# A broadcast load placed after the loads of chunk 1's attention, and a small copy placed after the first network

### Which function is being tuned?

```python
# retention attention, one (batch, head) state of 64x64 per head, 768 steps
for t in range(S):
    state = gamma * state + einsum('bhd,bhe->bhde', k[:, :, t], v[:, :, t])
    y[:, :, t] = scale * einsum('bhd,bhde->bhe', q[:, :, t], state)
x = y.transpose(0, 2, 1, 3).reshape(3072, 512)
# first network: 512 -> 2048 -> 512
h = x @ w_in
x = (maximum(h, 0) + alpha * minimum(h, 0)) @ w_out
# router: cosine similarity with 8 expert vectors
xn = x / (norm(x) + 1e-6); en = expert_emb / (norm(expert_emb) + 1e-6)
logits = xn @ en.T / tau
expert_idx = argmax(logits, axis=1); gate_w = softmax(logits)[expert_idx]
# each token goes through its own expert: 512 -> 1024 -> 512
out[mask] = gate_w[mask] * (maximum(x[mask] @ w1[e], 0) @ w2[e])
```

### What was edited?

The spread of the expert vectors, and the load of padding rows behind it, are issued after the loads of head pair 1 in chunk 1's turn instead of ahead of `load_v(1, 3)`. VectorE's wait for the spread and for the eighth vector moves from the first dot product of the router to the end of chunk 1's attention, ahead of the second network. The copy of the token numbers, with its wait for the constants, moves from ahead of the first network to behind its rows. The temperature `tau` and the second part of the masks each get a semaphore of their own.

```diff
-    s_vs_first, s_q_first, s_wlo_pool, s_zero = ...
+    s_vs_first, s_q_first, s_wlo_pool, s_zero, s_tau, s_masks_rest = ...
@@ sync
             load_v(0, 0)
-            sp.dma_start(C[:, QD + P:MASKS], consts[:, QD + P:MASKS]).then_inc(s_masks, 16)
+            sp.dma_start(C[:, QD + P:MASKS], consts[:, QD + P:MASKS]).then_inc(s_masks_rest, 16)
...
-            sp.dma_start(tau_in[0:1, :], tau[:, :]).then_inc(s_small, 16)
+            sp.dma_start(tau_in[0:1, :], tau[:, :]).then_inc(s_tau, 16)
@@ sync, def chunk(c, ...)
                     if hp == 0:
                         load_qk(c, 2)
                         load_qk(c, 3)
-                        if isinstance(c, int) and c == 1:
-                            spread_en()
                         load_v(c, 3)
                     if hp < 2 and following:
                         load_k(c, hp + 2)
...
                         load_v(c + 1, hp % 3)
                     if hp < 2 and following:
                         load_qk(c + 1, hp)
+                    if hp == 1 and isinstance(c, int) and c == 1:
+                        spread_en()
@@ tensor, after mlp(0)
             pe.wait_ge(s_const, due(s_const, 16))
-            pe.wait_ge(s_small, due(s_small, 32))
+            pe.wait_ge(s_tau, due(s_tau, 16))
@@ vector, def dots(c, first, count)
                     dve.wait_ge(s_xeA, due(s_xeA, 2 * c + 2))
-                    if isinstance(c, int) and c == 0:
-                        dve.wait_ge(s_en_all, due(s_en_all, 16))
-                        dve.wait_ge(s_en_last, due(s_en_last, 1))
@@ vector
             dve.wait_ge(s_whi, due(s_whi, 2))
+            mlp(0)
+            rows_out(0)
             dve.wait_ge(s_const, due(s_const, 16))
             ve.tensor_copy(token, token0)
-            mlp(0)
-            rows_out(0)
             dve.wait_ge(s_emb, due(s_emb, 1))
             ve.tensor_copy(enT, EMB_ps)
             ve.reciprocal(tau_sb[:, :], TAU_ps).then_inc(s_ent, 1)
 
             attention(1)
+            dve.wait_ge(s_en_all, due(s_en_all, 16))
+            dve.wait_ge(s_en_last, due(s_en_last, 1))
@@ gpsimd
-            pool.wait_ge(s_masks, due(s_masks, 32))
+            pool.wait_ge(s_masks_rest, due(s_masks_rest, 16))
```

More of the change, by code:

```diff
@@ L284, in build @@
     s_qk_ld = [sem(f"qk_ld{i}") for i in range(HP)]
-    s_vs_first, s_q_first, s_wlo_pool, s_zero = sem("vs_first"), sem("q_first"), sem("wlo_pool"), sem("zero")
+    s_vs_first, s_q_first, s_wlo_pool, s_zero, s_tau, s_masks_rest = sem("vs_first"), sem("q_first"), sem("wlo_pool"), sem("zero"), sem("tau"), sem("masks_rest")
     s_k_ld = [sem(f"k_ld{i}") for i in range(2)]
```

### What does the profiler show before the change?

How to read it: one execution, slowest core, us unless ns; L and a number is a source line. 1 busy time by engine, 2 the same in 40 slices (tenths; PEclk the granted TensorE clock), 3 DMA queues, 4 the chain that set the end, 5 groups by cost and what they waited for, 6 DMA issues and landing times.

```text
span 1015.9 us, 16636 instructions
## 1 busy us (share of the span) xinstructions
PE 964.3 (95%) x5446; PEld 797.7 (79%) x5447; DVE 581.1 (57%) x1057; ACT 256.8 (25%) x405; POOL 247.4 (24%) x197
## 2 busy tenths in 40 slices
PE   7999899999999999999999999379999999999994
PEld 6788688888888888888887888368888888888883
DVE  5546469637963797479736973943362342523540
ACT  3332111112111211121111112332362342523531
POOL 4342114331434143314331224400010010000000
PEclk9999999999999999999999999589999999999997
DMA  7431420023002300230020041284253331423310
GB/s 284 145 135 53 172 79 1 1 95 113 0 0 83 124 0 0 83 104 0 2 83 12 1 166 42 93 301 145 66 229 147 123 122 56 152 99 118 121 42 30
DMA packets 26446, 92.01 MB, mean 91 GB/s; under 512 B 3967, under 2 KB 4351, under 8 KB 22032
## 3 DMA queue, kind: packets, MB, share of 16 engines
q1 hardware_dynamic: 18016, 70.37, 18.9%
q0 software_dynamic: 4432, 13.40, 3.4%
q10 hardware_dynamic: 3952, 7.63, 2.7%
HBM read 78.77 MB, written 15.78 MB: 93 GB/s over the span
## 4 chain that ended last, share of the span: by engine, by line
PE 89%; DVE 5%; issue 2%; DMA 1%; ACT 1%; POOL 1%; SPq 0%; ACTq 0%; DVEq 0%; POOLq 0%
PE bank L655 24%; PE bank L646 24%; PE bank L769 15%; PE bank L745 15%; PE bank L551 2%; PE bank L756 2%; PE bank L597 2%; PE bank L567 2%; PE bank L729 1%; PE bank L584 1%; DVE en_all L1057 1%; DVE scratch L870 1%; DVE activations_split L881 1%; DVE scratch L875 1%; DMA en_all<-in_qk 1%
## 5 line engine op out<-in xcount | busy, mean ns | idle before, releaser
L655 PE MATMUL bank<-weights_split,activations_split 128*128 128x512 f32 x1152 | 278.3, 390 | 4.6 <-DVE activations_split L881 4.6
L646 PE MATMUL bank<-activations_split,weights_split 128*128 128x512 f32 x1152 | 277.6, 391 | 0.4 <-issue 0.4
L655 PEld LDWEIGHTS bank<-weights_split,activations_split 128*128 128x128 f32 x1152 | 215.3, 188 | 54.0 <-DVE activations_split L881 7.4
L646 PEld LDWEIGHTS bank<-activations_split,weights_split 128*128 128x128 f32 x1152 | 215.1, 188 | 45.9 <-issue 1.5
L1403 POOL TENSOR_TENSOR activations_split<-scratch,activations_split 128x512 fp32r<-128x512 f32 x84 | 114.7, 1366 | 333.2 <-ACT activations_split L1202 325.9
L1202 ACT CAST activations_split<-scratch 128x512 fp32r<-128x512 f32 x96 | 59.8, 622 | 424.0 <-DVE scratch L875 424.0
L769 PE MATMUL bank<-weights_split,activations_split 128*128 x648 | 156.2, 397 | 2.2 <-DVE activations_split L1135 2.2
L745 PE MATMUL bank<-weights_split,activations_split 128*128 x648 | 155.8, 396 | 1.8 <-DVE activations_split L1104 1.8
L769 PEld LDWEIGHTS bank<-weights_split,activations_split 128*128 128x128 f32 x648 | 120.9, 190 | 26.8 <-issue 2.4
L745 PEld LDWEIGHTS bank<-weights_split,activations_split 128*128 128x128 f32 x648 | 120.9, 190 | 26.2 <-issue 2.2
L870 DVE TENSOR_SCALAR scratch<-bank,alpha 128x512 f32<-128x512 f32 x96 | 71.8, 748 | 114.8 <-PE bank L646 114.4
(11 more groups left out here) (157 smaller groups left out, 701.3 us busy)
## 6 DMA issues: line engine op xcount, KB each, us to landing
attention<-in_w_exp SPq DMA_DIRECT2D x24, 1024.0 KB, 5.1
attention<-in_kv SPq DMA_DIRECT2D x43, 256.0 KB, 3.7
en_all<-in_w_exp SPq DMA_DIRECT2D x8, 1024.0 KB, 7.8
rows<-in_w_mlp SPq DMA_DIRECT2D x14, 512.0 KB, 3.3
rows<-expert_rows ACTq DMA_DIRECT2D x27, 257.0 KB, 2.9
attention<-in_qk SPq DMA_DIRECT2D x12, 512.0 KB, 4.9
scratch<-in_qk SPq DMA_DIRECT2D x10, 512.0 KB, 3.7
en_all<-en_rows SPq DMA_DIRECT2D x1, 1792.0 KB, 10.1
```

Of the source, the lines that this page charges most:

```text
L646: last = mm(H_ps[f % 2][:, :], win(a, kc, f), x[:, kc, :], start=(k == 0), stop=(k == 3 * KC - 1))
L655: last = mm(bank[j][:, :], x[f % 2][:, j * P:(j + 1) * P], wout(a, f), start=(f == 0 and n == 0), stop=(f == FB - 1 and n == 2))
```

### How long did it take before?

| What | us |
|---|---|
| time, median of 3 runs | 1018.47 (1018.39 to 1019.38) |
| the profiled execution: its own time, and its span | 1017.61, 1015.9 |
| TensorE matmuls busy (share of the span) | 964.3 (95%) |
| VectorE, ScalarE, GpSimd busy | 581.1, 256.8, 247.4 |
| granted TensorE clock, mean | 0.978 of full speed |
| first network's first hidden block: begins; the first activation step on it | 19.17; 23.79 |
| chunk 1's attention begins on TensorE | 113.98 |
| the spread is issued; the values and then the keys that follow it | 115.07; 117.70, 118.07 |
| GpSimd starts to scale those values, after 6.09 us of waiting for a DMA | 126.43 |
| second network begins on TensorE; its first activation step | 133.71; 136.77 |
| VectorE idle before the copy of the embedding transposes, which waits for TensorE | 1.25 |
| median time from issue to landing of a 256 KB load of keys or values, whole kernel | 3.7 |

### What did the forecast say?

The prediction took TensorE, busy for 95% of the span, to bound the kernel. Its terms, 1.7 (copy) + 5.2 (attention) - 0.5 (wait for the spread) = 6.4 us, gave 1012.0 us, between 1010.4 and 1014.6.

### Did it help?

The kernel needs nearly the same time, 0.47% less.

The changed kernel takes 1011.88 us (median of 9, 1011.04 to 1014.97), the kernel before, run beside it, 1017.55 us (median of 9, 1014.27 to 1019.38). The ratio is 0.9953, with a 95% interval of 0.994 to 0.9966: 0.34% to 0.6% faster. By the ratio that is 4.8 us (3.5 to 6.1), by the two medians 5.67. The profiled execution has a span of 1010.2 us (before 1015.9).

A forecast was written before the change was run, and what follows sets the result against it.

The forecast's parts named there:

- TensorE's 3.64 us stop: Chunk 1's attention, before head pair 2's state product: keys landing about 121.8 us remove it; 3.64 + 0.69 + 0.91 = 5.2 us.
- The wait for the spread: Ahead of the second network's first activation step, wanted at about 131.5 us: a new danger, about 0.5 us taken off.
- two landings: Spread in chunk 1's attention: lands at 130.5 us at 400 GB/s, or 132 at the pace of the spread before.
- The time of the issue: Spread in chunk 1's attention: issued at about 122.1 us in before's clock, with 2 MB of loads ahead.
- The pace of 400 GB/s: Loads in chunk 1's attention: this stretch's rate, by which the spread lands at 130.5 us.
- The copy: 1.7 us forecast: Start of the first network: without the 2.09 us copy the first activation step begins about 1.7 us sooner.
- The danger that the prediction named: Second network: spread lands about 7 us later, near 139, TensorE waits at half clock, kernel takes 1021 us; slower: chance 0.02.

### Why the prediction came out, and which of its terms were off

**The main cause is the order of the loads in chunk 1's attention.** The prediction said that TensorE's 3.64 us stop ahead of head pair 2's state product came from that pair's keys standing behind the 1,792 KB spread of the expert vectors in SyncE's queue, and that with the spread behind them the stop and the half clock after it would go, for 5.2 us. From the attention's begin to the next network's begin TensorE took 19.73 us before and 14.41 us after: 5.32 us. With the spread put back to its old place alone, a stop of 3.20 us and half clock behind it were back, the first activation step of the next network came 3.1 us later, and the kernel took 1016.28 us instead of 1011.88. By the ratios to the kernel before, 3.4 us of 4.8 hang on that one line. The trace names no releaser for the stop, but it has the landing of the keys: before, they took 8.9 us and landed at 127.0 us, and the product that reads them began at 127.01; with the change they took 3.2 us and landed 2.0 us before they were needed.

The Trainium skill says in "DMA: Bandwidth & Descriptors", section "Two DMAs through the same engine are not ordered", that within one queue of one DMA engine descriptors start in order. By that rule keys issued 3 us behind the spread do not start ahead of it, and the traces agree: before, the spread landed at 125.2 us and the keys at 127.0.

**The wait for the spread was mis-sized: 0.5 us taken off, 1.45 us measured.** The prediction put the issue of the spread at 122.1 us in the old kernel's clock, gave two landings, 130.5 us at 400 GB/s and 132 us at the pace of the spread before, and had VectorE want it at 131.5; the 0.5 us are the later of the two. How the earlier one is added up is not said: 2 MB of loads and 1,792 KB of spread, 3.9 MB, all still to be moved at 122.1 us, would take 9.8 us at 400 GB/s and land at 131.9, and how much had been moved by then is left out. In the old kernel's clock the spread landed at 130.77 + 1.81 = 132.6 us, while VectorE could have used it at 131.4. So the step that failed is the size of this term, in two parts. The landing came 0.6 us later than the later estimate, and from the landing to the activation step VectorE took 0.32 us, which the sum left out.

The time of the issue was not what failed. In the changed kernel's trace SyncE took 1.36 us to issue the 512 KB load ahead of the spread, and the spread was issued 9.1 us after the attention began, 1 us later than forecast. In four of the variants' traces with the same order of loads it was issued 8.16 us after the attention began, as forecast, and took 10.2 to 11.0 us; it landed 18.4 to 19.2 us after the attention began, against 18.6 in the changed kernel. The pace of 400 GB/s, read while the spread itself was moving, did not hold for the loads ahead of it (stretches of the changed kernel, 118 to 124 us; the last figure of a line is GB/s):

```profile
118.00:120.00 2.00, 2.00 (x42) 1.83 (x44) 1.26 (x3) 0.51 (x1) 1.48 (x2) 1.00 0.93 260
120.00:122.00 2.00, 2.00 (x42) 1.71 (x42) 1.42 (x3) 0.08 (x1) 0.00 (x0) 1.00 0.84 307
122.00:124.00 2.00, 2.00 (x38) 1.78 (x34) 0.86 (x2) 0.58 (x1) 0.00 (x0) 1.00 1.01 278
```

The DMA engines were busy for 84% to 100% of that time and moved 260 to 307 GB/s; why less than before stays open. With the spread issued ahead of the last 768 KB of loads, 6.8 us after the attention began, it landed at 127.9 us, TensorE idled 0.23 us instead of 1.68, and the kernel took 1010.88 us. With the wait alone put ahead of the dot products, the first instructions that read the spread, the idle time was 0.23 us as well, though the median of that kernel, 1012.02 us, was no lower.

The prediction also took the wait for one that was moved. It is a new one, since the old one was never part of the program. Its 1.45 us are the price of the place where it stands, not of the guarantee: ahead of the dot products the same guarantee cost no idle time.

**The copy: 1.7 us forecast, 1.41 us in the two traces.** The mechanism held: VectorE began the first activation step late, and TensorE idled 1.80 us, now 0.43. The forecast counted from the end of the hidden block at 22.05 us and left out the time from there to VectorE's begin; the step began 3.20 us after the network's begin, not 2.9. Why the copy took 2.09 us the prediction did not ask. It ended 0.03 us after an instruction of GpSimd that split a weight block. With the copy put back alone it took 2.01 us and again ended 0.03 us after that instruction; in its new place, where GpSimd was idle, it took 0.16 us; written by a reduction at the old place, beside GpSimd's instruction, the same 128x4 values took 0.16 us, and the kernel took 1012.21 us. The Trainium skill says in "SBUF — State Buffer", section "Who interferes with whom", that a VectorE `copy` may enter a mode that takes the port pair shared with GpSimd, where the second to issue is blocked until the first has finished, and that a `tensor_reduce` on this chip never contends. The traces agree on both: in the kernel before and in two variants the copy began 0.14 to 0.5 us after GpSimd's instruction and ended 0.02 to 0.03 us after it, and the reduction did not wait.

**The time itself was near because errors cancelled, which is luck.** The forecast was 1018.47 - 6.4, that is 1012.0 us, and 1011.88 was measured. But the gain was 5.67 us by the medians (4.8 by the ratio), not 6.4: the spread's wait cost 0.95 us more and the copy gave 0.3 us less than forecast, the attention gave 0.1 us more, 0.39 us came at the start by chance, and the median of before, 1018.47 us in 3 runs, was 1017.55 in 9. The danger that the prediction named, a spread that lands about 7 us later, near 139 us in the old kernel's clock, did not come near: it landed at 132.6.

### What carries over to other kernels?

A large load that nobody needs yet belongs behind the small loads that somebody waits for, but no further back than that: list for each load in the queue its issue, its landing and the time of its first reader, and put it in the last place where the landing is still early enough. Moving a load is half the change; look where its wait stands, and in the program that was built, since a condition on a loop index can drop it silently. A tiny VectorE copy from SBUF to SBUF on the critical path is to be read beside GpSimd's timeline: put it where GpSimd is idle, or in a form that the runs show not to wait.

### What did the runs show of the hardware that was not expected?

- After idle times of TensorE of about 2 us the granted clock fell in some executions and not in others. After 1.83 us (with the copy put back alone) it went to 0.50, and the next twelve multiplications took 4.61 instead of 3.02 us. With the copy put ahead of VectorE's weight split, 1.78 us of waiting for the spread were followed by a clock of 0.51 and again by 4.61 us for twelve multiplications. After 1.80 us in the profiled execution of before, and 1.68 us in that of the changed kernel, the clock stayed at 1.00. With the copy written as a reduction TensorE idled 2.18 us behind the wait for the spread, and the clock then was 0.54 and 0.61 (stretches, 133 to 141 us):

```profile
135.00:137.00 2.00, 2.00 (x7) 1.56 (x6) 1.97 (x6) 0.00 (x0) 0.00 (x0) 0.54 0.00 0
137.00:139.00 2.00, 2.00 (x7) 1.55 (x6) 2.00 (x6) 1.24 (x3) 1.14 (x1) 0.61 0.00 0
```

- That goes with the spread of the times. Of 27 executions of the kernel before, the 8 with a mean clock of 0.981 or more took 1014.45 to 1016.58 us, the 13 with 0.976 or less 1017.60 to 1020.21. A short idle time thus costs its length and, in some executions, about 1.6 us more (4.61 - 3.02); which ones was not tried.
- In each of the six traces with the spread moved behind loads, one issue on SyncE took 1.18 to 1.36 us, where others take 0.33 to 0.67: the 512 KB load ahead of the spread in the changed kernel, the spread itself in three variants, the load of padding rows in one, and a 256 KB load with the spread placed earlier. It began 7.7 to 8.7 us after the attention had begun. In the two traces with the spread at its old place no issue took that long. In the changed kernel it did not make the spread land later. Its cause stays open.
- The constants took 11.1 to 12.3 us from issue to landing at the start of the kernel, as the eight traces show, and were there only at 20.4 to 21.8 us, just as the first network needed VectorE.
